# Routing behind the scores in VectorE's query step

**Profile.** The page is one execution under the profiler, slowest core; times in us unless marked ns, Lnnn a source line. Parts: engine busy times, 40 slices in busy tenths (PEclk is TensorE's granted clock), DMA queues, the critical chain, the costliest instruction groups (busy, mean ns, idle before and its releaser), DMA issues.

```text
span 1462.5 us, 46673 instructions
## 1 busy us (share of the span) xinstructions
PE 1364.0 (93%) x14154; PEld 1061.0 (73%) x14155; DVE 1067.7 (73%) x4203; ACT 884.9 (61%) x2491; POOL 566.4 (39%) x609
## 2 busy tenths in 40 slices
PE   8898798887899999999999999899999999999995
PEld 7788688776576767676767677677777777777773
DVE  4359899988888888888888888765655555555553
ACT  5367465645577777677767676555555555455552
POOL 1006567667633333333333333333333333333333
PEclk9999898977999999999999999999999999999997
DMA  5855564332411222222222111221111111111110
GB/s 172 231 182 176 155 203 129 104 106 72 148 50 58 72 59 71 60 71 55 71 60 56 44 44 52 79 77 48 51 45 49 49 44 47 43 51 47 47 51 25
DMA packets 78619, 118.99 MB, mean 81 GB/s; under 512 B 13071, under 2 KB 44537, under 8 KB 78537
## 3 DMA queue, kind: packets, MB, share of 16 engines
q1 hardware_dynamic: 58553, 74.01, 17.9%
q0 software_dynamic: 19840, 43.99, 9.4%
q10 hardware_dynamic: 144, 0.00, 0.0%
HBM read 77.59 MB, written 41.01 MB: 81 GB/s over the span
## 4 chain that ended last, share of the span: by engine, by line
PE 51%; DVE 29%; issue 11%; ACT 4%; DVEq 3%; DMA 2%; POOL 0%; ACTq 0%; SPq 0%; POOLq 0%
PE ps L1822 7%; PE ps L1823 7%; PE ps L1824 7%; PE ps L1804 7%; PE ps L1806 7%; PE ps L1805 7%; DVE arena L1444 5%; PE ps L1593 2%; PE ps L1747 2%; DVE arena L1305 2%; DVEq L1359 1%; PE ps L1618 1%; ACT W L633 1%; DVE W L922 1%; PE ps L1667 1%
## 5 line engine op out<-in xcount | busy, mean ns | idle before, releaser
L785 ACT ACTIVATE arena<-ps 128x512 f16<-128x512 f32 x736 | 431.9, 598 | 361.0 <-PE ps L1806 354.5
L1444 DVE SCALAR_TENSOR_TENSOR arena<-ps,arena 128x512 f16<-128x512 f32 x736 | 494.7, 686 | 188.9 <-ACT arena L785 177.0
L1822 PE MATMUL ps<-W,arena 128*128 x2944 | 537.4, 221 | 15.9 <-DVE arena L1444 13.9
L1823 PE MATMUL ps<-W,arena 128*128 x2944 | 536.1, 221 | 0.0
L1824 PE MATMUL ps<-W,arena 128*128 x2944 | 535.8, 221 | 0.0
L1822 PEld LDWEIGHTS ps<-W,arena 128*128 128x128 f16 x2944 | 288.3, 98 | 93.2 <-issue 35.0
L1823 PEld LDWEIGHTS ps<-W,arena 128*128 128x128 f16 x2944 | 288.3, 98 | 60.1
L573 POOL DMA_INDIRECT sorted<-arena,posi x184 | 180.2, 979 | 335.1 <-DVE posi L1015 285.3
L573 POOL DMA_INDIRECT out<-kT,posi x184 | 179.0, 973 | 328.0 <-DVE posi L1388 275.7
L1824 PEld LDWEIGHTS ps<-W,arena 128*128 128x128 f16 x2944 | 288.5, 98 | 0.0
L1804 PE MATMUL ps<-arena,W 128*128 128x512 f16 x736 | 280.5, 381 | 6.4 <-DVE arena L1305 3.1
(11 more groups left out here) (252 smaller groups left out, 2054.6 us busy)
## 6 DMA issues: line engine op xcount, KB each, us to landing
arena<-sorted SPq DMA_DIRECT2D x96, 260.0 KB, 2.6
W<-in_k SPq DMA_DIRECT2D x28, 384.0 KB, 3.8
W<-in_v SPq DMA_DIRECT2D x28, 384.0 KB, 5.0
W<-in_q SPq DMA_DIRECT2D x28, 384.0 KB, 5.5
wst<-in_moe_w SPq DMA_DIRECT2D x16, 512.0 KB, 4.4
wst<-in_moe_w POOLq DMA_DIRECT2D x16, 512.0 KB, 4.6
sorted<-padrow SPq DMA_DIRECT2D x18, 260.0 KB, 3.0
sorted<-arena,posi POOLq DMA_INDIRECT x184
```

What stands on the lines that cost most here:

```text
L785: act.activation(hh[c], ps[:, c % 4, :], ACT.Relu).then_inc(f.hhi, 1)
L1444: STT(hl[c], ps[:, c % 4, :], 0.0, hh[c], ALU.max, ALU.subtract).then_inc(f.hlo, 1)
L1822: mm(out, hh[c][:, at], wh, start=first, stop=False, skip_group_check=True)
L1823: mm(out, hh[c][:, at], wl, start=False, stop=False, skip_group_check=True)
```

**Starting point.**

| what | value |
|---|---|
| median of 3 runs | 1461.65 us (1461.35 to 1462.25) |
| profiled execution | 1464.21 us, span 1462.5 us |
| TensorE, VectorE busy over the span | 93%, 73% |
| VectorE busy in 100 to 340 us | 34.9 to 37.4 of every 40 us |
| TensorE busy in 100 to 340 us | 31.6 to 39.0 of every 40 us |
| granted TensorE clock in 100 to 340 us | 0.78 to 1.00 of full |

**Computes.**

```python
agent_v = softmax(scale * agents @ k.T) @ v          # B = 2, 49 agents, N = 11456, width 128
x = softmax(scale * q @ agents.T) @ agent_v          # 22912 tokens
# routed feed-forward 1: 8 experts, F = 1024
logits = (x/|x|) @ (emb/|emb|).T / tau;  e = argmax(logits);  p = max softmax(logits)
x = p * (relu(x @ w1[e]) @ w2[e])
# routed feed-forward 2: the same with logits = x @ w_gate and other weights
out = p * (relu(x @ w1b[e]) @ w2b[e])
```

**Modification.** In VectorE's step, `route_first` is called right behind `route_second` and ahead of the key maxima, the value differences, and the scaling, low parts and maxima of the weights. In an odd step there is no `route_second`, so it stands right behind the scores.

```diff
@@ for g in range(LAST): VectorE
                 if g % 2 == 0:
                     route_second((g - 6) // 2, (g - 8) // 2)
+                if g % 2 and 0 <= (g - 5) // 2 < UNITS:
+                    route_first((g - 5) // 2)
                 for n in k_max_at.get(g, []):
                     k_max(n)
...
                 n = W_AT.get(g, -1)
                 if n >= 0:
                     w_absmax(0, n // E, n % E)
-                if g % 2 and 0 <= (g - 5) // 2 < UNITS:
-                    route_first((g - 5) // 2)
                 if g == 2 * SEEN_UNITS + 9:
                     early_table(0)
```

**Forecast.** VectorE's own work, about 36 of every 40 us in the query steps, was taken as the floor. Gains of 2.4 and about 1.5 us, less 1.5 us, gave 2.4 us net: 1459.2 us, range 1455.0 to 1463.2.

**Effect.** About level: a run takes 0.42% more time than it did.

The changed kernel takes 1468.49 us (median of 6 runs, 1466.03 to 1472.01), the kernel before 1461.95 us (median of 6, 1460.36 to 1464.26). The ratio is 1.0042, interval [1.0027, 1.0057]: slower by about 6.1 us (4.0 to 8.3). Its profiled execution took 1466.03 us, the quickest of its six, with a span of 1464.4 us. That of the kernel before took 1464.21 us, which is near the slowest of its six, so the two profiles lie 1.8 us apart and not 6.

What follows compares the result with a forecast made beforehand.

Steps and rivals of the forecast that it cites:

- the last term of its sum of gains and costs: Four steps: value exponentials starting about 2.8 us later hold TensorE and ScalarE up; 1.5 us taken off the gain.
- 2.4 us and 1.5 us of gains: Query steps, scaled rows sooner: 2.4 us from the clearest case and about 1.5 us from smaller ones.
- The clearest case: Weight piece at 290.26 delays rows to 293.27; TensorE stands 2.02 us, VectorE then waits 0.65 and 1.78 us for scores.
- Most of the 16.1 us only moves to another wait: TensorE's 16.1 us of waits for scaled rows, in 13 places, mostly move elsewhere, as VectorE's own work is the floor.
- The strongest way to slower: TensorE drops to its lower clock at other places and routing waits for ScalarE's squares: 1465 us; slower by over 0.2%, chance 0.13.

**Why the prediction was wrong.**

The forecast was a gain of 2.4 us, to 1459.2 us, range 1455.0 to 1463.2. The kernel became slower by 0.42% (interval 0.27% to 0.57%), 1468.49 us beside 1461.95 us.

**The main cause is the late value differences.** In steps 21 to 27 the change put VectorE's routing ahead of the subtraction that ScalarE's value exponentials wait for. Moved behind the routing alone, with all else as before, they make the kernel 0.46% slower (0.32% to 0.59%), as much as the whole change. Put back ahead of the routing alone in the changed kernel, they leave it 0.11% above the kernel before (0.00% to 0.21%).

**How they cost.** ScalarE has a fixed order, and the value exponential stands in it ahead of the weight's high part and of the next step's query copy and squares. In the changed kernel ScalarE stood 2.61 us at that exponential in step 27, its squares of step 28 ended at 209.94 us, and VectorE's second half of the routing, which reads its ranks out of the bank that those squares read and waits for them first, stood 1.70 us. The seven steps from 23 to 30 took 36.67 us instead of 33.42, and three such waits are 2.98 of these 3.25 us. With ScalarE's exponentials moved behind its squares those waits were gone and the stretch took 35.04 us. Half of the loss stayed there in another form, in part of that order's own making: TensorE's value sums (2.86 us of matmuls) start late, the next scores queue behind them, and VectorE waited 1.5 us for scores instead of 0.2.

**The step of the prediction that failed** is the last term of its sum of gains and costs: "take off 1.5 us" for value exponentials that start about 2.8 us later in four steps. The delay itself was right (2.7 us in step 27). What it does was named in one direction only: it would "hold TensorE and ScalarE up". Its size was guessed from the exponential's own delay, and not followed to what comes behind it in ScalarE's order and back to VectorE. With the new order in the value steps alone the kernel was 4.8 us slower (3.1 to 6.7), and by the traces of the kernel before and the changed one 3.25 us were lost in seven steps. In the profile before this could be seen: between steps 27 and 28 ScalarE had no gap between the unit's exponentials and the end of the squares at 207.19 us, and VectorE wanted them at 208.53 us. That left 1.3 us for a delay of 2.7 us, a wait of 1.4 us; it became 1.70 us, as VectorE also read the scores of step 28 at 207.09 instead of 207.37 us.

**The gain was sized from an accident.** The sum set 2.4 us and 1.5 us of gains against that cost. The clearest case, 2.4 us of waits for scores in steps 49 and 50 behind rows that came late, was one execution's. The stretch from the scores of step 47 to those of step 51 took 20.05 us in that profile, but 18.68, 18.39 and 18.38 us in three other kernels that had the old order there. With the new order it took 18.80, 17.63, 17.63 and 17.64 us. So early rows seem to shorten it, by about 1 us on the means (18.9 and 17.9 us), not by 2.4; one of the four with the new order lies among the old ones. The granted clock there was 0.66 in the profile of the forecast, 0.72 to 0.73 in the other three with the old order, and 0.73 and three times 0.81 with the new one. Over the gate steps, with the new order in them alone, the kernel was 0.12% faster (0.24% faster to no change), about 1.8 us, which is the part of the forecast that holds: late rows cost a little where no value work is. In the key steps the times tell nothing (0.02% faster to 0.25% slower), though by the traces steps 8 to 20 were 0.1 to 1.1 us shorter with the new order.

**"Most of the 16.1 us only moves to another wait" was right.** TensorE's waits for the unit's scaled rows fell from 16.1 to 3.7 us, by 12.4. Its waits for score differences (two places), the gate's columns and the value exponentials rose from 5.8, 1.3, 2.4 and 1.7 us to 9.6, 4.1, 5.7 and 4.0 us, by 12.2 us together.

**The strongest way to slower was half right.** It was given a chance of 0.13. It said that TensorE would fall to its lower clock elsewhere and that the routing, right behind the scores, would wait for squares. The clock was no cause of the whole: its mean over the span is 0.970 after and 0.966 before, and over the query steps (88 to 365 us) 0.89 and 0.88. The first half of the routing did wait for squares, 2.2 us in two places, of which 2.03 us stood in step 21; the steps 20 to 22 took 11.47 us, beside 9.59 to 11.00 us in the four kernels that had the routing behind the weight work there. This wait isn't the value differences' doing alone: with them put back ahead of the routing it was still 1.28 us. The costly wait for squares was in the second half of the routing, one step on.

**What stays open.** The times show 4 to 8 us, the step times of the two profiles 3.6 us, and the kernel with only the value differences moved shows 6.7 us against 4.5 us in its steps 23 to 30. Each profile is one execution, and stretches with the same order differ between executions. Ahead of the scores of step 5, where all the kernels have the same order, the eight profiles took 89.6 to 94.1 us; behind those of step 60 they took 1108.6 to 1110.2 us; and step 6 to 7 took 3.79 us in three and 5.4 us in five, whatever the order. The Trainium skill, "TensorE: Matmul & The Clock Gate", in "What's actually happening", says of the start of a kernel that the number of matmuls that run at the lower clock changes from run to run of the same kernel. What these traces show is alike but in mid-kernel: the stretch from step 6 to 7 ran at a granted clock of 1.00 in three executions and of 0.62 to 0.68 in five. Whether such differences account for the rest was not tried. Nor is it shown why the kernel with the value differences put back still stands 0 to 3.1 us above the kernel before.

**What to carry to other kernels.**

When a block is moved ahead of others on an engine that has a fixed order, ask of each block that it overtakes who waits for it, what stands behind that wait on the other engine, and whether the first engine needs any of that one step later; the slack to compare with is that of the last link. Leave ahead of the block what feeds another engine in the same step. Expect little from moving it past work that nobody waits for at once: past the weight pieces of the gate steps alone it gained 0.12% (none to 0.24%), and past keys and weight pieces in all steps, with the value differences left ahead, nothing (0.11% slower, 0.00% to 0.21%). A gain read off one execution's clock drop should be checked against how the same stretch runs in another execution.

**What was not expected of the hardware.**

Executions of one stretch split cleanly in two: steps 6 to 7 took 3.79 us in the profiles of three kernels and 5.39 to 5.43 us in those of five, with both orders in each group. The granted clock there was 1.00 in the three and 0.62 to 0.68 in the five. Steps 23 to 30, in which TensorE was busy for 33.3 of 33.4 us at a granted clock of 1.00, were repeatable to 0.04 us in three kernels with the same order there (33.42, 33.43, 33.46 us).
